# Moving low parts and early key updates from GpSimd to VectorE in the first two feed-forward periods

**Profiler page.** One profiled execution on the slowest core, in us unless ns is written; L12 is line 12 of the kernel. 1 busy time (PEld: TensorE's weight loads), 2 busy tenths in 40 slices (PEclk: granted clock), 3 DMA queues, 4 the chain that ended last, 5 costly groups with the idle time before them and its releaser, 6 DMA issues.

```text
span 985.8 us, 27742 instructions
## 1 busy us (share of the span) xinstructions
PE 955.4 (97%) x11732; PEld 788.6 (80%) x11732; DVE 503.7 (51%) x718; ACT 390.9 (40%) x680; POOL 277.7 (28%) x221
## 2 busy tenths in 40 slices
PE   5789989999999999999999999999999999999998
PEld 4768768788888888788887878888888888888897
DVE  5878665565757575664315663343343343433422
ACT  2735633443544353443435443242242332323322
POOL 2236454444636354545332542000000000000000
PEclk9999999999999999999999999999999999999999
DMA  6743313203130312112002322002021020020110
GB/s 205 215 125 94 105 44 109 82 19 93 40 99 2 98 56 77 43 37 82 2 2 96 98 87 73 1 5 61 1 47 17 0 59 5 6 58 0 17 17 33
DMA packets 85868, 56.90 MB, mean 58 GB/s; under 512 B 53760, under 2 KB 78080, under 8 KB 85760
## 3 DMA queue, kind: packets, MB, share of 16 engines
q1 hardware_dynamic: 82912, 43.87, 16.5%
q10 hardware_dynamic: 2848, 11.44, 3.3%
HBM read 45.84 MB, written 9.44 MB: 56 GB/s over the span
## 4 chain that ended last, share of the span: by engine, by line
PE 90%; issue 4%; DVE 3%; ACT 1%; POOL 1%; DMA 1%; ACTq 0%; DVEq 0%; POOLq 0%
PE ps L1568 8%; PE ps L1569 8%; PE ps L1573 8%; PE ps L1592 7%; PE ps L1588 6%; PE ps L1589 6%; PE ps L1185 6%; PE ps L1073 6%; PE ps L1208 5%; PE ps L1187 5%; PE ps L1194 5%; PE ps L1214 5%; PE ps L1210 5%; PE ps L1135 2%; PE ps L1090 1%
## 5 line engine op out<-in xcount | busy, mean ns | idle before, releaser
L1513 DVE TENSOR_TENSOR g<-g 128x512 f32<-128x512 f32 x96 | 66.9, 696 | 246.8 <-ACT g L1430 246.2
L1430 ACT ACTIVATE g<-ps 128x512 f32<-128x512 f32 x112 | 67.0, 598 | 277.8 <-PE ps L1573 273.5
L671 POOL TENSOR_TENSOR glo<-g,ghi 128x512 fp32r<-128x512 f32 x80 | 111.6, 1395 | 232.5 <-ACT ghi L504 232.5
L878 DVE SCALAR_TENSOR_TENSOR g<-e,g 128x512 f32<-128x512 f32 x80 | 63.7, 796 | 141.3 <-ACT g L498 141.3
L1568 PE MATMUL ps<-xhi,wts 128*128 128x512 f32 x336 | 131.0, 390 | 0.7 <-ACT xhi L489 0.7
L1569 PE MATMUL ps<-xhi,wts 128*128 128x512 f32 x336 | 130.9, 390 | 0.0
L1588 PE MATMUL ps<-ghi,wts 128*128 128x512 f32 x294 | 114.5, 389 | 0.0
L1589 PE MATMUL ps<-ghi,wts 128*128 128x512 f32 x294 | 114.4, 389 | 0.0
L497 ACT ACTIVATE e<-ps 128x512 f32<-128x512 f32 x80 | 47.8, 598 | 164.2 <-PE ps L1194 164.2
L1185 PE MATMUL ps<-xhi,wts 128*128 128x512 f32 x240 | 99.7, 415 | 0.2 <-ACT g L498 0.2
L1187 PE MATMUL ps<-xhi,wts 128*128 128x512 f32 x240 | 95.3, 397 | 0.0
(11 more groups left out here) (126 smaller groups left out, 1560.4 us busy)
## 6 DMA issues: line engine op xcount, KB each, us to landing
raw<-w SPq DMA_DIRECT2D x52, 192.0 KB, 2.5
q<-qk SPq DMA_DIRECT2D x22, 256.0 KB, 4.3
gate<-fl SPq DMA_DIRECT2D x10, 512.0 KB, 5.4
k<-qk SPq DMA_DIRECT2D x10, 512.0 KB, 3.5
x<-xo ACTq DMA_DIRECT2D x6, 768.0 KB, 3.3
xs<-x ACTq DMA_DIRECT2D x6, 768.0 KB, 4.5
v<-vn SPq DMA_DIRECT2D x11, 384.0 KB, 3.3
out<-PT SPq DMA_DIRECT2D x240, 16.0 KB, 1.4
```

The source lines that it names most:

```text
L671: nc.gpsimd.tensor_tensor(out=glo[:, f % 2, :], in0=g[:, f % 2, :], in1=ghi[:, f % 2, :].bitcast(F32), op=ALU.subtract).then_inc(s_glo, 1)
```

**Old kernel.**

| | us |
|---|---|
| measured, median of 3 | 986.93 (985.86 to 987.18) |
| profiled execution, its own time | 987.6 |
| its span in the profile | 985.8 |
| TensorE (PE) busy | 955.4 (97%) |
| VectorE (DVE) busy | 503.7 (51%) |
| ScalarE (ACT) busy | 390.9 (40%) |
| GpSimd (POOL) busy | 277.7 (28%) |
| share of the chain that ended last | PE 90%, issue 4%, DVE 3%, ACT 1%, POOL 1%, DMA 1% |

**Computes.**

```python
def _attn_ref(q, k, v, f_logit):          # (4, 8, 768, 48) each
    f = 1.0 / (1.0 + np.exp(-f_logit))
    for t in range(S):
        state = f[:, :, t, :, None] * state + np.einsum('bhd,bhe->bhde', k[:, :, t], v[:, :, t])
        y[:, :, t] = np.einsum('bhd,bhde->bhe', q[:, :, t], state)

def _moe_ref(x, w_in, w_out):             # 3072 tokens, 384 -> 2048 -> 384
    h = x @ w_in
    g = np.where(h > 0.0, h, np.exp(np.minimum(h, 0.0)) - 1.0)
    return g @ w_out

def _moe2_ref(x, w_in, w_out):
    h = np.maximum(x @ w_in, 0.0)
    return h * h @ w_out
```

**Change tried.** In the periods of c = 1 VectorE makes all 15 low parts of steps 0 to 14 (`low`) and the key updates of levels 0, 1 and 2 of units (1, 0), (1, 1) and (1, 2) (`own_updates`, which calls the helper `own_k_update` that the kernel already had); GpSimd keeps the key updates of levels 3 to 6, `keep_last` and `decay_state`. VectorE's order in these periods is written anew: among other things `step(1, 2, 3)` stands ahead of `activate(1, 14)`, the query update of level 6 of unit (1, 1) stands behind the updates of unit (1, 2), and the first low part stands behind the first two weight splits. The weight splits of chunks 22 to 31, dealt out in groups of 4, 4 and 2 at steps 8, 10 and 11, now come in twos, and the order on ScalarE follows.

```diff
--- before.py
+++ after.py
@@ -42,7 +42,8 @@
 
 def split_at(c, f):
 
-    return {0: range(16, 18), 2: range(18, 20), 4: range(20, 22), 8: range(22, 26), 10: range(26, 30), 11: range(30, 32)}.get(f, ()) if c == 1 else ()
+    return {0: range(16, 18), 2: range(18, 20), 3: range(20, 22), 5: range(22, 24), 7: range(24, 26), 9: range(26, 28),
+            10: range(28, 30), 12: range(30, 32)}.get(f, ()) if c == 1 else ()
 
 
 def chunk_at(i):
@@ -559,15 +560,12 @@
             gates(1, 2, True)
             nc.scalar.activation(warm[:, 1:2], warm[:, 0:1], ACT.Exp)
             high(1, 4)
-            split_weights(split_at(1, 4))
-            hidden_copies(1, 5)
-            high(1, 5)
+            ffn_step(5)
             take5(1, 0)
             hidden_copies(1, 6)
             high(1, 6)
             take6(1, 0)
-            hidden_copies(1, 7)
-            high(1, 7)
+            ffn_step(7)
             krow_copy(1, 0)
 
         def second_period():
@@ -577,11 +575,11 @@
             gates(1, 3, True)
             nc.scalar.activation(warm[:, 1:2], warm[:, 0:1], ACT.Exp)
             high(1, 9)
+            split_weights(split_at(1, 9))
             ffn_step(10)
             hidden_copies(1, 11)
             high(1, 11)
             take5(1, 1)
-            split_weights(split_at(1, 11))
             ffn_step(12)
             hidden_copies(1, 13)
             take6(1, 1)
@@ -706,43 +704,20 @@
             low(c, f + 6)
 
         def first_period():
-            low(1, 0)
-            k_update(1, 0, 1)
-            low(1, 1)
-            k_update(1, 0, 2)
-            low(1, 2)
             k_update(1, 0, 3)
-            low(1, 3)
             k_update(1, 0, 4)
-            k_update(1, 1, 0)
             keep_last(1, 1)
-            low(1, 4)
-            low(1, 5)
             k_update(1, 0, 5)
-            k_update(1, 1, 1)
-            low(1, 6)
             k_update(1, 0, 6)
-            k_update(1, 1, 2)
-            low(1, 7)
             k_update(1, 1, 3)
 
         def second_period():
-            low(1, 8)
             decay_state(1, 0)
-            low(1, 9)
             k_update(1, 1, 4)
-            k_update(1, 2, 0)
             keep_last(1, 2)
-            low(1, 10)
-            low(1, 11)
             k_update(1, 1, 5)
-            k_update(1, 2, 1)
-            low(1, 12)
             k_update(1, 1, 6)
-            k_update(1, 2, 2)
-            low(1, 13)
             k_update(1, 2, 3)
-            low(1, 14)
             decay_state(1, 1)
 
         keep_last(0, 0)
@@ -751,7 +726,6 @@
             k_update(0, 0, l)
             k_update(0, 1, l)
         keep_last(1, 0)
-        k_update(1, 0, 0)
         first_period()
         second_period()
         for c in range(2, NC):
@@ -877,6 +851,14 @@
             dve.wait_ge(s_r, nth(c, f + 1))
             nc.vector.scalar_tensor_tensor(out=g[:, f % 2, :], in0=e[:, f % 2, :], scalar=-1.0, in1=g[:, f % 2, :],
                                            op0=ALU.add, op1=ALU.min).then_inc(s_g, 1)
+
+        def low(c, f):
+
+            dve.wait_ge(s_ghi, nth(c, f + 1))
+            if begun(c, f, 2):
+                dve.wait_ge(s_o, nth(c, f - 1))
+            nc.vector.tensor_tensor(out=glo[:, f % 2, :], in0=g[:, f % 2, :],
+                                    in1=ghi[:, f % 2, :].bitcast(F32), op=ALU.subtract).then_inc(s_glo, 1)
 
         def rest(c, h, l):
 
@@ -923,60 +905,84 @@
             if more(c, h, 2):
                 reciprocals(c, h + 2, 3)
 
-        def ffn_step(f):
-            activate(1, f)
-            split_weights(split_at(1, f))
+        def own_updates(c, h, l):
+            q_update(c, h, l)
+            own_k_update(c, h, l)
 
         def first_period():
-            ffn_step(0)
-            q_update(1, 0, 1)
+            activate(1, 0)
+            split_weights(split_at(1, 0))
+            low(1, 0)
+            own_updates(1, 0, 1)
             rest(1, 0, 1)
             activate(1, 1)
-            q_update(1, 0, 2)
+            low(1, 1)
             activate(1, 2)
+            own_updates(1, 0, 2)
+            low(1, 2)
             rest(1, 0, 2)
             split_weights(split_at(1, 2))
+            activate(1, 3)
             q_update(1, 0, 3)
-            activate(1, 3)
+            low(1, 3)
             rest(1, 0, 3)
+            split_weights(split_at(1, 3))
+            activate(1, 4)
             q_update(1, 0, 4)
-            activate(1, 4)
-            q_update(1, 1, 0)
+            own_updates(1, 1, 0)
+            low(1, 4)
             rest(1, 0, 4)
             rest(1, 1, 0)
-            split_weights(split_at(1, 4))
             activate(1, 5)
-            step(1, 0, 5)
-            step(1, 1, 1)
+            low(1, 5)
+            split_weights(split_at(1, 5))
+            q_update(1, 0, 5)
+            own_updates(1, 1, 1)
             activate(1, 6)
-            step(1, 0, 6)
-            step(1, 1, 2)
+            rest(1, 0, 5)
+            rest(1, 1, 1)
+            low(1, 6)
+            q_update(1, 0, 6)
+            own_updates(1, 1, 2)
             activate(1, 7)
+            rest(1, 0, 6)
+            rest(1, 1, 2)
+            low(1, 7)
+            split_weights(split_at(1, 7))
             step(1, 1, 3)
 
         def second_period():
-            ffn_step(8)
+            activate(1, 8)
+            low(1, 8)
             state_update(1, 0)
-            ffn_step(9)
+            activate(1, 9)
+            low(1, 9)
+            split_weights(split_at(1, 9))
+            activate(1, 10)
             q_update(1, 1, 4)
-            activate(1, 10)
-            q_update(1, 2, 0)
+            own_updates(1, 2, 0)
+            low(1, 10)
             rest(1, 1, 4)
             rest(1, 2, 0)
             split_weights(split_at(1, 10))
             activate(1, 11)
-            step(1, 1, 5)
-            step(1, 2, 1)
-            split_weights(split_at(1, 11))
-            ffn_step(12)
+            low(1, 11)
+            q_update(1, 1, 5)
+            own_updates(1, 2, 1)
+            activate(1, 12)
+            rest(1, 1, 5)
+            rest(1, 2, 1)
+            low(1, 12)
+            split_weights(split_at(1, 12))
+            activate(1, 13)
+            own_updates(1, 2, 2)
             q_update(1, 1, 6)
-            activate(1, 13)
-            q_update(1, 2, 2)
+            low(1, 13)
+            rest(1, 2, 2)
             rest(1, 1, 6)
-            rest(1, 2, 2)
-            q_update(1, 2, 3)
+            step(1, 2, 3)
             activate(1, 14)
-            rest(1, 2, 3)
+            low(1, 14)
             state_update(1, 1)
 
         nc.vector.memset(e[:, 0, :], 0.0).then_inc(s_warm, 1)
@@ -1007,7 +1013,8 @@
         state_update(0, 1)
         split_weights(range(12, FIRST_SPLIT))
         first_x_split()
-        step(1, 0, 0)
+        own_updates(1, 0, 0)
+        rest(1, 0, 0)
         first_period()
         second_period()
         for c in range(2, NC):
```

**Estimate beforehand.** TensorE was taken to set the end. Gains of 2.0 us (level-3 copy), 0.7 (two other waits) and 2.5 (clock), less 1.0 (late low parts), made 4.2 us: from 986.9 to 982.7 us, range 979.0 to 987.0.

**After the run.** Change in run time: -0.21%.

| | before | after |
|---|---|---|
| median | 986.98 us (20 executions, 985.2 to 990.26) | 985.35 us (20 executions, 982.4 to 988.39) |
| ratio, with 95% interval | | 0.9979 (0.9971 to 0.9988) |
| profiled execution, its own time | 987.6 | 982.4 |
| its span | 985.8 | 980.6 |
| DVE / POOL busy | 503.7 / 277.7 | 503.7 / 245.3 |

The ratio is a gain of about 2.1 us, with an interval of 1.2 to 2.9 us; the plain medians are 1.6 us apart. The two profiled executions are 5.2 us apart: the one of before is a little above its median, the one of after is the fastest of 20. Their difference must not be read as the effect of the change.

What follows compares the result with a forecast made beforehand.

Steps and rivals of the forecast that it cites:

- one for the code behind the edited periods: After the two periods the diff touches: the forecast's sum lists no gain or loss there.
- The wait of 2.00 us before the state products would go: End of second period: level-3 masked copy, queued on VectorE behind activate(1, 14), moves ahead of it; 2.0 us gained.
- Of 1.92 us of two waits, 0.7 would be won: End of second period: waits of 1.10 us (level-2 query update) and 0.82 us (masked copy); only 0.7 us regained.
- That VectorE would get time back: VectorE, given 10.3 plus 6.2 us more work, regains some: activation 1.53 us beside GpSimd key work, 0.69 us without.
- About 2.5 of 3.1 us of lost clock would come back: TensorE's clock at 0.69 over 140 to 150 us loses 3.1 us; less idle time before it regains about 2.5.
- 1.0 us would be lost to low parts that come late: Low parts reach TensorE later in VectorE's longer queue, notably the first, behind two weight splits; 1.0 us lost.

**Why the forecast of a 4.2 us gain came out at twice the measured one.**

**The main cause.** Two terms of the sum failed: one for the clock, which was far too large, and one for the code behind the edited periods, which was put at nothing. The waits of TensorE in the two edited periods were worth more than forecast, not less. The forecast had 2.0 + 0.7 - 1.0 = 1.7 us for them. From the first hidden step to the first of the next chunk the kernel before took 101.2 us where its clock did not fall there, and the changed kernel 98.0 and 98.4 us in two profiles: 2.7 to 3.1 us won, with TensorE idle for 2.8 and 3.0 us in place of 6.0.

Half of that was given back 280 us later, in a stage whose code the change does not touch. At 434 us TensorE waited 1.3 us for a masked copy of VectorE, and the stage from 424 to 515 us took 88.3 us against 86.8, or 89.8 where TensorE's clock fell to 0.73 behind the wait. The reason is the place in VectorE's instruction stream. The kernel before with 46 idle one-column memsets on VectorE, as many instructions as the change adds there, showed the same wait and 88.3 us; the changed kernel with 82 more of them, a shift of 128 in all, had no wait, 86.8 us again, and ran at 0.9949 (0.9929 to 0.9969) of the kernel before, where the change alone had 0.9979 (0.9971 to 0.9988).

What is left is for the clock: 2.1 us measured, less the 2.7 to 3.1 us, plus the 1.5 us, is 0.5 to 0.9 us by an estimate, where the forecast had 2.5. The lists of clocks say much the same: the median of the mean clocks is 0.995 in 35 executions of the kernel before and 0.996 in 32 of the changed kernel, which over 985 us is 1 us by an estimate.

What happens at 434 us is this. An activation starts 0.45 us after ScalarE ends what it waits for, where it otherwise starts 0.10 us after; by this lag the last of the three splits of x behind it runs into GpSimd's low part, and the three take 2.98 us in place of 1.89; and the masked copy that TensorE needs comes that much too late.

That the late start goes with the loading of instructions is seen in the traces. A transfer of 8,192 bytes on one of the two instruction queues begins 0.6 to 0.7 us after it in all four profiles that have it, and none lies within 10 us in the four others. Why such a transfer goes with a late start is open. The page of the profile counts 22 instruction transfers in 0.18 MB on that queue and 86 in 1.41 MB, about 16,384 bytes each, on the other. The Trainium skill (Vector Engine (DVE) Microarchitecture Reference, Instruction fetch and dispatch) gives an instruction 64 bytes, by which the smaller kind would be 128 instructions by an estimate. A shift by 128 did restore the old timing. The Trainium skill (Runtime: NRT & Kernel Launch, Instruction fetch mechanics) describes instruction memory as refilled in 16 KiB blocks of 256 instructions, with the cost of a crossing mostly hidden. Here one queue moves half such blocks, and one place in the stream costs 0.35 us on VectorE and 1.5 us in the end; where page and measurement differ, the measurement decides. That 128 is a period was not tested: one shift that helps does not prove it.

**The wait of 2.00 us before the state products would go.** Right. It is gone, and it is due to the masked copy of level 3 standing ahead of an activation that needed later work of TensorE. That edit alone on the kernel before gave 0.9986 (0.9973 to 0.9999), and undoing it alone in the changed kernel brought the wait back and left 0.9989 (0.9977 to 1.0): 1.3 to 1.4 us at the median rather than 2.0. In the one profile of the edit alone, waits of 1.14 and 1.66 us without a visible releaser, against 0.54 us without it, took all of it back; what they are was not settled.

**Of 1.92 us of two waits, 0.7 would be won.** The size was a little low, the reason wrong. The wait for the query update (1.10 us) went entirely: query and key update of level 2 took 0.68 us each on VectorE, one behind the other, where the query update alone had taken 1.64 us beside GpSimd. The second stayed at 0.86 us with another engine at its end. The forecast looked only for VectorE's longer queue; what got longer was one of the instructions left on GpSimd. That VectorE would get time back was right, and more so: its busy time stayed at 503.7 us. But the row that was to show it, a query update of 0.69 us at 139.84 us, was no case without GpSimd, which ran a key update from 139.88 us on; the two engines can cost either of them the time. The key update of level 6, in the changed kernel:

```profile
133.01 4.68 POOL L663 TENSOR_TENSOR k<-k,decay_late 128x512 f32<-128x512 f32 x1 [7.16 <-PE ps L1080]
```

and in the second profile of the kernel before:

```profile
134.14 1.50 POOL L665 TENSOR_TENSOR k<-k,decay_late 128x512 f32<-128x512 f32 x1
```

It took three times as long while VectorE, already at work when it began, ran back to back from 133 to 137 us, and the key transposes wait for it. The three other profiles with the new division of work have 4.66 or 4.67 us. The Trainium skill (SBUF — State Buffer, SBUF: two separate sides) describes the ports that VectorE and GpSimd share as an exclusive lock held for a whole instruction, with two-operand VectorE instructions on SBUF among its users; by that rule a dense run on VectorE starves GpSimd. This trace agrees with 4.68 us beside VectorE instructions of 0.68 us, against 1.50 us beside an activation of 1.53 us: one of the two engines gives way. No run tested it by itself.

**About 2.5 of 3.1 us of lost clock would come back.** This is the step that failed most. The 3.1 us were read from one execution, at a granted clock of 0.69 from 140 to 150 us. The price was right: the two profiles of the same program, with and without the fall, differ by 104.33 - 101.16 = 3.2 us in these periods. But a second profile of the kernel before had the same waits, the same 7.9 us of TensorE work in the stretch, and a clock of 1.00, and so had the one with 46 memsets. A cost that is absent from two of three profiles of the old order cannot be entered whole into a forecast of the median; in what share of the executions it comes is not shown. Nor did the falls vanish with the waits: in one profile of the changed kernel one came at 440 us instead, at 0.73, behind the new wait, and with the level-3 copy put behind again one came at each place (0.83 over 140 to 150 us, 0.66 over 440 to 445 us). What the change gave back at the median was 0.5 to 1 us by the estimates above. The lists of clocks point the same way (6 of 32 executions of the changed kernel at 0.991 to 0.995, against 18 of 35 before), but they do not say at which place the clock was low.

**1.0 us would be lost to low parts that come late.** No low part was late: TensorE's list has no wait for one from 50 to 160 us, and two that stood there before, 0.7 us for a high part at 69 us and 0.3 us for GpSimd's low part at 124 us, are gone. VectorE's longer queue showed in another place, a masked copy of level 1 that keeps TensorE's product of level 2 waiting for 0.78 us near the end of the first period:

```profile
92.73 1.08 PE L1080 MATMUL ps<-q,k 48*60 48x32 f32 x64 [0.78 <-DVE PT L808]
```

**Summed by waits** the gain is 2.0 + 1.1 + 1.0 for those that went, less 0.8 for the copy in the first period and 1.3 for the one at 434 us: 2.0 us, beside a measured 2.1 us. That they meet so closely is in part luck, since this sum leaves out the clock and the waits without a releaser, and the time of the stages gives 2.7 to 3.1 less 1.5 us. The forecast had 2.0 + 0.7 + 2.5 - 1.0. The direction came from the waits, that of the reordered copy above all, and was right; the size failed on a clock term taken from a single execution and on a cost behind the edited region that no row of the edited region could show.

**What to carry to other kernels.**

Before a fall of the clock is entered into a sum, look at a second execution of the same program: here the waits repeated to 0.1 us and the fall did not. After moving instructions between engines, compare the waits of the stages that were not edited as well; a lag of 0.35 us at one place of an instruction stream can bring two engines into collision, and a few idle instructions where the engine idles anyway show in a trace whether the place is to blame. And when work goes from GpSimd to VectorE, follow what stays on GpSimd, since it can be slowed by what the other engine now runs without a pause.

**What the runs showed of the hardware that was not expected.**

- The start of one VectorE instruction behind its releaser was 0.10 us or 0.45 us by how many VectorE instructions came before it, and the late start stood 0.6 to 0.7 us ahead of a transfer of 8,192 bytes of instructions. In eight profiles it took one of the two values and nothing between: 1.71 us of idle time in the three without added instructions and in the one shifted by 128, 2.06 us in the four shifted by 46.
- A GpSimd product of 128x512 values took 4.68 us where the VectorE instructions of that size beside it took 0.68 us each, and 1.50 us where the VectorE activation beside it took 1.53 us.
- TensorE's granted clock over the same 10 us of the same program was 0.69 in one execution and 1.00 in another, at 7.93 and 7.94 us of busy time.
